# Attention in units of 128 tokens by all eight heads, in blocks of 64 queries on 64x64 tiles, with a v tile behind every unit

## What was changed

A unit is now 128 tokens by all eight heads: two blocks of 64 queries, 96 keys a block, 12 units in all. Scores go on 64x64 tiles of the array (two halves of the contraction rows by two halves of the output), and so do the places of the two blocks in PSUM; exponentials are 128 partitions by 96 columns. One finished unit gives all 512 channels of 128 tokens, and one v tile of the feed-forward is laid behind every unit from step 3 on, with one u tile in front of it from step 5 on. Three weight chunks are split by ScalarE before the first exponentials, there are three buffers for raw chunks instead of two, and two for queries and keys, and for values, instead of three. The first v tile and the first u tile wait for their weights one chunk at a time. The last three v tiles too are now copied raw from PSUM before their gelu, as the others were.

```diff
-QB = 3 * CHUNK
+QB = 2 * CHUNK
 CTX = LEFT + QB + RIGHT
 KEYS = N_MEM + CTX
 NBLK = S // QB
-UB = 4
-UQ, UK = UB * QB, UB * KEYS
-NPAIR = B * H // 2
-NPR = 2 * NPAIR
-NROW = 2 * B
-N_C = QB // CHUNK
-MQ, MK = QB, 2 * UK
+NP = H // 2
+NC = 2
+TQ = NC * QB
+NU = B * S // TQ
+UQ, UK = NP * NC * QB, NP * NC * KEYS
+N_T = QB // CHUNK
+N_M = NC * N_T
+N_VAR = 3
+MQ, MK = TQ, N_VAR * KEYS
...
-QK_RING, V_RING, A_RING, M_RING = 3, 3, 3, 4
+QK_RING, V_RING, A_RING, M_RING = 2, 2, 3, 4
...
+F_ORDER = (("v", 0), ("v", 1), ("u", 0, 0), ("v", 2), ("u", 0, 1), ("v", 3), ("u", 0, 2), ("v", 4),
+           ("u", 0, 3), ("v", 5), ("u", 1, 0), ("v", 6), ("u", 1, 1), ("v", 7), ("u", 1, 2), ("v", 8),
+           ("u", 1, 3), ("v", 9), ("u", 2, 0), ("v", 10), ("u", 2, 1), ("u", 2, 2), ("u", 2, 3),
+           ("v", 11), ("u", 3, 0), ("u", 3, 1), ("u", 3, 2), ("u", 3, 3))
+F_AT = {what: f for f, what in enumerate(F_ORDER)}
+F_LATE = F_AT["u", 2, 1]
+F_LAST = F_AT["v", 11]
+ATTN_STEPS = NU + 2
+
+
+def f_slots(i):
+
+    v = F_AT.get(("v", i - 3)) if 3 <= i < ATTN_STEPS else None
+    u = v - 1 if i >= 5 and v is not None else None
+    return u, v
...
+    ring = [("o", 0)]
+    for i in range(3, ATTN_STEPS):
+        ring += [("f", f) for f in f_slots(i) if f is not None]
+        ring += [("o", i - 2)]
+    return ring + [("f", f) for f in range(F_LATE, F_LAST)]
...
+SPLIT_FIRST = (0, 1, 2)
+SPLIT_AT = {4: 3, 5: 4, 6: 4, 7: 5, 8: 6, 9: 6, 10: 7, 11: 7, 12: 8, 13: 8, 14: 9, 15: 10, 16: 11}
+RAW_SLOT = [j % 3 if j < C_O else j % 2 for j in range(N_CHUNK)]
...
+    first = [("qk", 0), ("chunk", 0), ("chunk", 1), ("qk", 1), ("chunk", 2), ("v", 0), ("chunk", 3),
+             ("qk", 2), ("v", 1), ("chunk", 4), ("qk", 3), ("chunk", 5)]
...
             def f_tile(f):
 
-                r = f // TILES_R
-                kind, m = f_work(f)
-                if f == 0:
-                    pe.wait_ge(w_lo, C_V + N_V)
-                if f == 3:
-                    pe.wait_ge(w_lo, C_U + N_U)
+                kind, i = F_ORDER[f][:2]
                 if f < F_LAST:
                     ring_free(pe, ("f", f))
                 elif f < F_LAST + 4:
-                    pe.wait_ge(exped, 2 * UB * NPR)
+                    pe.wait_ge(exped, 2 * NP * NU)
                 else:
                     pe.wait_ge(free_f, f - 3)
-
-                def x_ready(t):
-                    pe.wait_ge(x_lo, KT * r + t + 1)
-
                 if kind == "v":
-                    last = product(f_bank(f), P, HALF_FF, lambda h, t: x_r[:, h, t, m * P:(m + 1) * P],
-                                   lambda h, t: wv_r[:, h, t, :], KT, x_ready)
+
+                    def weights_ready(t):
+                        pe.wait_ge(w_lo, C_V + t + 1)
+
+                    pe.wait_ge(x_lo, i + 1)
+                    last = product(f_bank(f), P, HALF_FF, lambda h, t: x_r[:, h, t, i * P:(i + 1) * P],
+                                   lambda h, t: wv_r[:, h, t, :], KT, weights_ready if i == 0 else None)
                 else:
-                    last = product(f_bank(f), P, TB, lambda h, t: wu_r[:, h, t, m * P:(m + 1) * P],
-                                   lambda h, t: x_r[:, h, t, r * TB:(r + 1) * TB], KT, x_ready)
+                    d = F_ORDER[f][2]
+
+                    def weights_ready(t):
+                        pe.wait_ge(w_lo, C_U + t + 1)
+
+                    pe.wait_ge(x_lo, 3 * (i + 1))
+                    last = product(f_bank(f), P, TB, lambda h, t: wu_r[:, h, t, d * P:(d + 1) * P],
+                                   lambda h, t: x_r[:, h, t, i * TB:(i + 1) * TB], KT,
+                                   weights_ready if (i, d) == (0, 0) else None)
                 last.then_inc(tile_f, 1)
...
             def scores(n):
 
                 s, bank = n % QK_RING, 2 * (n % 2)
-                if n % KT == 0 and n // KT < 2:
-                    pe.wait_ge(mask_ok, 2 * (n // KT + 1))
+                if n == 0:
+                    pe.wait_ge(mask_ok, 2)
                 if n >= 2:
-                    pe.wait_ge(exped, 2 * UB * (n - 1))
+                    pe.wait_ge(exped, 2 * NP * (n - 1))
                 pe.wait_ge(qk_in[s], 16 * (n // QK_RING + 1))
-                mk = MQ + UK * (n // KT % 2)
+                i = n % ST
+                mk = MQ + KEYS * (0 if i == 0 else 2 if i == ST - 1 else 1)
                 for e in range(2):
                     rows = slice(D * e, D * e + D)
-                    nc.tensor.matmul(psum[0:QB, bank + e, :], mask_b[rows, 0:MQ],
-                                     mask_b[rows, mk:mk + UK], start=True, stop=False)
-                for j in range(UB):
-                    for e in range(2):
-                        rows = slice(D * e, D * e + D)
-                        last = nc.tensor.matmul(psum[0:QB, bank + e, j * KEYS:(j + 1) * KEYS],
-                                                qk_sb[rows, s, j * QB:(j + 1) * QB],
-                                                qk_sb[rows, s, UQ + j * KEYS:UQ + (j + 1) * KEYS],
-                                                start=False, stop=(j == UB - 1))
+                    nc.tensor.matmul(
+                        psum[:, bank + e, 0:NP * KEYS].rearrange("p (j k) -> p j k", j=NP),
+                        mask_b[rows, 0:MQ],
+                        mask_b[rows, mk:mk + KEYS].rearrange("p (j k) -> p j k", j=1).broadcast_to([D, NP, KEYS]),
+                        start=True, stop=False)
+                for p in range(NP):
+                    for c in range(NC):
+                        for e in range(2):
+                            rows = slice(D * e, D * e + D)
+                            at_q, at_k = (p * NC + c) * QB, UQ + (p * NC + c) * KEYS
+                            last = nc.tensor.matmul(
+                                psum[QB * c:QB * c + QB, bank + e, p * KEYS:(p + 1) * KEYS],
+                                qk_sb[rows, s, at_q:at_q + QB], qk_sb[rows, s, at_k:at_k + KEYS],
+                                start=False, stop=(p == NP - 1))
                 last.then_inc(scored, 1)
 
             def transposes(n):
                 if n == 0:
-                    pe.wait_ge(ident_ok, 2)
+                    pe.wait_ge(ident_ok, 3)
                 if n >= 1:
                     pe.wait_ge(at_copied, n)
                 for e in range(2):
                     pe.wait_ge(normed, 2 * n + e + 1)
-                    for j in range(UB):
-                        last = nc.tensor.transpose(psum[:, 4 + e, j * QB:(j + 1) * QB],
-                                                   a_sb[n % A_RING][0:QB, e, j, :], ident[0:QB, :])
+                    for p in range(NP):
+                        for c in range(NC):
+                            rows = slice(QB * c, QB * c + QB)
+                            at_q = (e * NP + p) * QB
+                            last = nc.tensor.transpose(psum[0:KEYS, 4 + c, at_q:at_q + QB],
+                                                       a_sb[rows, n % A_RING, e, p, :], ident[rows, :])
                     last.then_inc(transposed, 1)
 
             def attend(n):
...
                 pe.wait_ge(v_in[s], 16 * (n // V_RING + 1))
                 pe.wait_ge(at_copied, n + 1)
                 ring_free(pe, ("o", n))
-                for j in range(UB):
-                    for e in range(2):
-                        last = nc.tensor.matmul(
-                            psum[D * e:D * e + D, o_bank(n), j * QB:(j + 1) * QB],
-                            v_sb[:, s, e, j, :], at_sb[:, n % 2, e, j * QB:(j + 1) * QB],
-                            start=True, stop=True)
+                for p in range(NP):
+                    for c in range(NC):
+                        for e in range(2):
+                            at_t = (p * NC + c) * QB
+                            last = nc.tensor.matmul(
+                                psum[D * e:D * e + D, o_bank(n), at_t:at_t + QB],
+                                v_sb[0:KEYS, s, c, 2 * p + e, :], at_sb[n % 2][0:KEYS, c, e, p, :],
+                                start=True, stop=True)
                 last.then_inc(attended, 1)
 
             for i in range(ATTN_STEPS):
-                f1, f2 = F_SLOTS.get(i, (None, None))
-                if i < NPR:
+                u, v = f_slots(i)
+                if i < NU:
                     scores(i)
-                if f1 is not None:
-                    f_tile(f1)
+                if i == 3:
+                    attend(0)
+                if u is not None:
+                    f_tile(u)
                 if i >= 2:
                     transposes(i - 2)
-                if f2 is not None:
-                    f_tile(f2)
-                for n in attends(i):
-                    attend(n)
-            for f in range(F_AFTER, N_F):
+                if v is not None:
+                    f_tile(v)
+                if i >= 3:
+                    attend(i - 2)
+            for f in range(F_LATE, len(F_ORDER)):
                 f_tile(f)
...
```

(233 more changed lines are left out.)

137 lines of the change are left out of this document (41 added, 96 removed).

## What the kernel has to compute

```python
# q, k, v: (2, 8, 768, 64); mem_k, mem_v: (2, 8, 8, 64); chunks of 32 queries
for c in range(768 // 32):
    keys = concat(mem_k, k[:, :, max(0, 32*c - 16) : min(768, 32*c + 32 + 8)])   # v the same way
    a = softmax(q[:, :, 32*c : 32*c + 32] @ keys.T / 8)       # sum + 1e-9
    out[:, :, 32*c : 32*c + 32] = a @ vals
x = out in (batch, token, 512)
h = gelu(x @ w_in)                          # 512 x 1024
u, v = h[..., :512], h[..., 512:]
v = (v - mean) / sqrt(var + 1e-6) * g_ln
x = x + (u * (w_sg @ v + b_sg)) @ w_out     # w_sg 768 x 768, over the tokens
h = relu(x @ w_in2)                         # 512 x 1024
c = convolution of 3 taps over the tokens, per channel
out = (h * sigmoid(c) ) @ w_out2            # 1024 x 512
```

## The kernel as it stood

| | |
|---|---|
| median of 3 runs | 352.94 us (352.45 to 353.16) |
| profiled execution, its own time | 351.44 us |
| its span in the profile | 349.4 us |
| PE busy | 337.5 us, 97% of the span |
| DVE, ACT, POOL busy | 54%, 50%, 38% |
| PE on the chain that ended last | 92% |
| mean granted TensorE clock | 0.985 of full |
| DMA traffic | 25.18 MB, 72 GB/s in the mean |

### Its profile

One profiled execution on the slowest core, in us unless ns is written; L12 is line 12 of the kernel. 1 busy time (PEld: TensorE's weight loads), 2 busy tenths in 40 slices (PEclk: granted clock), 3 DMA queues, 4 the chain that ended last, 5 costly groups with the idle time before them and its releaser, 6 DMA issues.

```text
span 349.4 us, 5751 instructions
## 1 busy us (share of the span) xinstructions
PE 337.5 (97%) x2196; PEld 310.0 (89%) x2196; DVE 186.9 (54%) x275; ACT 173.5 (50%) x500; POOL 132.4 (38%) x140
## 2 busy tenths in 40 slices
PE   7597999999999999999999999999999999999997
PEld 6476889789788989999999999999999988888886
DVE  4476535454348944899654433599999982000000
ACT  3957986687676655300002222688898762110101
POOL 2874463355355877876427877000000000000000
PEclk9788999999999999999999999999999999999999
DMA  6947343362220300022000232111210001101111
GB/s 215 322 161 244 109 160 115 121 196 84 62 64 6 101 0 2 1 61 62 0 2 30 64 81 67 30 32 31 62 30 2 0 0 63 61 30 60 41 51 60
DMA packets 12279, 25.18 MB, mean 72 GB/s; under 512 B 1622, under 2 KB 1878, under 8 KB 12252
## 3 DMA queue, kind: packets, MB, share of 16 engines
q1 hardware_dynamic: 12246, 24.81, 22.5%
q10 hardware_dynamic: 6, 0.01, 0.0%
HBM read 21.67 MB, written 3.15 MB: 71 GB/s over the span
## 4 chain that ended last, share of the span: by engine, by line
PE 92%; ACT 2%; POOL 2%; DMA 1%; DVE 1%; issue 1%; SPq 0%; POOLq 0%; ACTq 0%
PE psum L412 81%; PE psum L468 3%; PE psum L482 3%; PE psum L494 3%; DMA raw<-weights 1%; PE psum L463 1%; POOL wv_r L359 1%; ACT a_sb L761 1%; POOL wv_r L350 0%; DVE negmax L589 0%; POOL a_sb L969 0%; DVE x_r L610 0%; DVE at_sb L605 0%; ACT wv_r L348 0%; ACT vn_r L813 0%
## 5 line engine op out<-in xcount | busy, mean ns | idle before, releaser
L412 PE MATMUL psum<-y_r,i_hi 128*128 128x384 f32 x256 | 65.0, 334 | 0.0
L412 PE MATMUL psum<-sg_r,vn_r 128*128 128x384 f32 x288 | 50.1, 334 | 0.0
L412 PEld LDWEIGHTS psum<-sg_r,vn_r 128*128 128x128 f32 x288 | 50.0, 188 | 0.1
L969 POOL TENSOR_TENSOR a_sb<-a_sb,rinv 96x512 f32<-96x512 f32 x32 | 32.6, 1038 | 43.0 <-DVE rinv L598 43.0
L412 PEld LDWEIGHTS psum<-y_r,i_hi 128*128 128x128 f32 x256 | 46.3, 188 | 0.0
L761 ACT ACTIVATE a_sb<-psum,bias 96x128 f32<-96x128 f32 x128 | 44.8, 364 | 0.7 <-PE psum L482 0.2
L412 PE MATMUL psum<-y_r,i_lo 128*128 128x384 f32 x128 | 42.8, 334 | 0.0
L891 ACT ACTIVATE y_r<-yw 128x384 fp32r<-128x384 f32 x16 | 8.4, 526 | 62.7 <-DVE yw L702 62.7
L412 PE MATMUL psum<-x_r,wu_r 128*128 128x384 f32 x192 | 36.6, 342 | 0.4 <-ACT u_x L791 0.4
L412 PE MATMUL psum<-wv_r,x_r 128*128 128x512 f32 x144 | 35.9, 401 | 0.0
L412 PEld LDWEIGHTS psum<-x_r,wu_r 128*128 128x128 f32 x192 | 33.0, 188 | 1.1 <-ACT u_x L791 0.6
(11 more groups left out here) (87 smaller groups left out, 585.8 us busy)
## 6 DMA issues: line engine op xcount, KB each, us to landing
raw<-weights SPq DMA_DIRECT2D x37, 256.0 KB, 2.7
qk_sb<-qk SPq DMA_DIRECT2D x16, 448.0 KB, 4.4
v_sb<-v_win SPq DMA_DIRECT2D x16, 256.0 KB, 2.8
result<-ob SPq DMA_DIRECT2D x11, 256.0 KB, 2.0
b_bc<-b_sg SPq DMA_DIRECT2D x1, 384.0 KB, 4.0
result<-ob SPq DMA_DIRECT2D x2, 128.0 KB, 1.7
mask_in<-masks ACTq DMA_DIRECT2D x1, 13.1 KB
mask_in<-masks SPq DMA_DIRECT2D x1, 13.1 KB
```

Of the source, the lines that this page charges most:

```text
L412: last = nc.tensor.matmul(psum[0:m, bank, 0:n], stat(a, t), mov(b, t), start=(t == 0 and i == 0), stop=(t == tiles - 1 and i == 2))
L969: nc.gpsimd.tensor_tensor(a, a, r.broadcast_to([QB, UB, KEYS]), ALU.mult)\
```

## Expected

TensorE's own work was taken to set the time up to the gate stage: 23 + 70 + 30.3 + 2 = 125.3 us against 131, 5.7 us less, later stages unchanged, so 347.2 us; range 339.5 to 355.5 us.

## Timing with the edit

Run time went down by 1.2%.

The changed kernel takes 349.53 us (median of 4 runs, 347.41 to 352.95) against 353.05 us of the kernel before on the same chip; the ratio is 0.9879, 95% interval 0.983 to 0.9929, so it is 1.2% faster, clear of the noise. The ratio leaves the run of 352.95 us out as disturbed, the median does not. A later set of 7 runs gave 349.00 against 351.71 us, ratio 0.9914 (0.9885 to 0.9942).

A forecast was written before the change was run, and what follows sets the result against it.

The forecast's parts named there:

- The start of the tiles: First feed-forward: its first tile wants one finished unit instead of four, so starts at about 23 us instead of 32.6.
- The price of a unit: Attention on TensorE: at about 36 ns per score or sum instruction, one of twelve larger units costs 3.2 us.
- Work left behind the first tile: Attention left after 23 us: eight scores with mask, ten transposes and eleven sums, 30.3 us.
- The way to slower: Attention: instructions with weight load never under some 50 ns; remainder 42 us, gate stage at 137, 358.9 us; slower given 0.24.
- The tiles: First feed-forward on TensorE before the gate stage: its 28 tiles take 70 us, kept by the change.
- the waits: TensorE before the gate stage: 2 us of waits on u's weights.

## Review

### Why the prediction was right, and which terms were off

I forecast 347.2 us, 5.7 less than before, in a range of 339.5 to 355.5, with faster the likeliest. Measured are 349.5 us, 3.5 less (2.7 less in a second set of runs, 349.0 against 351.7). The direction and the mechanism hold: less work of attention on TensorE and an earlier start of the tiles. Several terms were off and partly cancelled, which is luck: with the true price of a unit and the rest as it was, the forecast would have been 343.3 us.

**The main cause of the measured outcome.** In front of the spatial product TensorE sets the time, and everything behind its start takes 218.1 to 218.2 us in both profiles. The change took 10.0 us of attention off TensorE (12 units of 2.75 us instead of 16 of 2.69, by the two traces), and its tiles of the first feed-forward, laid from step 3 on, keep TensorE supplied while the softmax of the next units runs. Without the second half the first brings nothing: with the tiles moved back to step 6, and ScalarE's evictions to match, the kernel took 353.9 us, 4.9 more than the changed kernel beside it and more than the kernel before (351.7 on that chip), although a unit cost the same at full clock. Of the 10 us, 1.5 were left in the profiled execution. 4.5 went to longer waits of TensorE (13.9 us against 9.4), 8.3 us of the waits being for q and k in the first 20 us. The other 4.0, by arithmetic from the traces and not by a run of their own, went to TensorE's lower clock level behind such waits, 1.2 GHz instead of 2.4 (a v tile of 3.0 us took 5.1 at 24 us and 4.2 at 43 us), and to switches of the array's tiling. In a second profile the first tile took 3.0 us and not 5.1, and 3.5 us were left.

**The start of the tiles**, put at 23 us because a tile now needs one finished unit and not four: it came at 24.4, 1.4 us later. The kernel with the tiles from step 6 shows that this is real gain and not filling that is given back.

**The price of a unit**, put at 3.2 us by a guess of 36 ns an instruction: it is 2.75. The scores on four tiles take 26 ns an instruction, the transposes 36, the sums 34. With neighbouring scores on two tiles only, the scores of a unit took 1.20 us instead of 0.82. Work left behind the first tile was 8 x 1.09 + 10 x 0.58 + 11 x 1.08 = 26.4 us, not 30.3: the forecast was too dear by 3.9 us.

**The way to slower**, that an instruction with its weight load never costs under some 50 ns: false for these shapes, by the same 26 ns. Its sum was slightly off too: 8 x 1.95 + 10 x 0.8 + 11 x 1.6 is 41.2 us and not 42, which puts that rival at 358.1 us.

**The tiles, put at 70 us, and the waits, put at 2**, are the terms that were too low. TensorE waited 4.1 us behind the first tile: 2.0 for u's last chunk, as forecast, but also 1.6 at the end of attention for the copy of x and 0.5 for an eviction, which the sum left out. The tiles took the other 74.9 us up to 129.8 instead of 70, of which 3.3 are the two v tiles at the lower clock. So the sum 23 + 70 + 30.3 + 2 = 125.3 us was in truth 24.4 + 74.9 + 26.4 + 4.1 = 129.8. I had counted the wait and not the clock that falls behind it. Splitting two of u's weight chunks one step earlier, with nothing else changed but the order of the loads behind them, brought 4.0 us (344.98 against 349.00), twice the 2.0 us of the wait itself. The rest is the clock: from the start of the first u tile to the end of the v tile behind it the two profiles differ by 3.76 us, 2.02 of wait and 1.74 of slower matmuls, and the granted clock from 40 to 50 us went from 0.83 to 1.00.

The rest of the tiles' price is the switch of the array's tiling. The v tile takes 2.95 us behind transposes of 64 rows, where it took 2.79 behind those of 96 rows; in the kernel before, too, it took 2.97 where it stood behind scores of 64 rows. By the two chains of waits 13 more tiles stand behind such a switch than before, about 2 us, an estimate. The Trainium skill, "TensorEngine Tiling (Array Packing)", section Key Properties, says that a change of tiling mode drains TensorE; the trace agrees, at 0.16 us each. No run isolates it.

**What stays open.** The start of the tiles waits for the loads of q and k (640 KB each instead of 448, DMA share 1.02 from 10 to 20 us). Whether their bytes or their place in the queue set it, no run separates: putting the first exponentials and the third load of q and k ahead of weight chunks did not help (ratio 0.9937), since the third load still let its scores go at 15.6 us, and the fourth was issued at 16.1 us instead of 11.1, behind a chunk whose buffer was still in use. What the lower clock from 10 to 30 us costs in the median was not settled: 25 extra matmuls in the waits moved the fall of the clock from the second ten microseconds to the third and left the time where it was (0.9916).

### What to carry to other kernels

Cost small matmuls by tiles that run side by side and by their count, not by columns alone, and then ask whether TensorE is supplied: here 10 us less work gave 3.5. Lay the next stage's tiles as soon as one unit is done, and bring their weights in before the first of them asks; a wait of 2 us on the engine that sets the time cost 4, because the clock fell behind it. Look at what the tiles cover as well: laid between transposes and sums, they hide VectorE's copy in between. When a reordered load comes late, look what stands in front of it in the queue. Where everything behind a point costs the same in every variant, read each variant by the time of that point.

### What the runs showed of the hardware

Sixty-four by 64 tiles in fp32: 32 instructions of 96 columns in 0.82 us, 26 ns from one to the next with a weight load for each, and 37.5 ns with neighbours on two tiles only. The Trainium skill, "TensorE: Matmul & The Clock Gate", section "Wait — 56ns, not 53.3ns?", states that start to start never drops below about 25 ns; the trace agrees, with 26 ns; whether that limit is what holds these scores, no run here shows.

The first tile met the lower clock in one profiled execution of the changed kernel and not in the other, 5.07 us against 2.95, and that is the difference between their spans, 348.0 and 345.9 us. The mean granted clock tells less than such durations: within the seven later executions 345.8 us went with 0.975 and 347.2 us with 0.995, and two of the profiles read 1.00 for a stretch in which the scores took 1.56 us instead of 0.89 and 2.25 instead of 1.27.
